# Attention, token mixing and gated MLP on one core: the last unit's raw result turned between two halves of theta's second tile, and an earlier place for normalise in four groups

## What was changed

On VectorE, in the groups with g % 6 == 5 (5, 11, 17, 23), normalise is issued before the two maxima of the group instead of behind them. On TensorE, behind the attention, the 12 matmuls of theta's second tile are cut into two halves of 6, and turn_o of the last unit stands between them; turn_x of the last unit stands behind the second half, ahead of theta(2), where it stood between theta(2) and theta(3) before. The wait for the last exponentials stays ahead of theta(2). The operations and their number are the same.

```diff
             def group(g):
 
+                if g % 6 == 5:
+                    normalise((g - 5) // 2)
                 for m in (2 * g, 2 * g + 1):
                     maxima(m)
                 if g % 2 == 1:
-                    if g >= 5:
+                    if g >= 5 and g % 6 != 5:
                         normalise((g - 5) // 2)
                     weights((g - 3) // 2)
                 for m in (2 * g - 2, 2 * g - 1):
@@ TensorE
-            def x_times_theta(t):
-                for c in range(KC):
+            def x_times_theta(t, blocks=range(KC)):
+                for c in blocks:
                     mm = product(theta_ps(t), xth[x_set(t)][:, c, :], xtl[x_set(t)][:, c, :], th_hi[:, c, :],
                                  th_lo[:, c, :], c == 0, c == KC - 1)
                 return mm
@@ TensorE, behind the last group
             for m in (ALL - 2, ALL - 1):
                 times_v(m)
             turn_x(UNITS - 2)
-            theta(1)
+            pe.wait_ge(s_xtl[1], 1)
+            x_times_theta(1, range(0, KC // 2))
             turn_o(UNITS - 1)
+            x_times_theta(1, range(KC // 2, KC)).then_inc(s_theta[1], 1)
+            turn_x(UNITS - 1)
             pe.wait_ge(s_exp, 2 * ALL)
-            theta(2)
-            turn_x(UNITS - 1)
-            theta(3)
+            for t in range(2, 4):
+                theta(t)
```

## The program it belongs to

```python
# attention: batch 2, heads 8, seq 768, head_dim 64; 4 sinks, window 128
scores = scale * q @ k.T                      # kept: sinks, and 0 <= i - j < 128
a = exp(scores - max); a = a / (sum(a) + 1e-9)
x = (a @ v), heads side by side               # (2, 768, 512)
# token mixing
theta = x @ w_theta
zr, zi = x * cos(theta), x * sin(theta)
y = w_tok_r @ zr + w_tok_i @ zi               # over the 768 tokens
u = x + y
x = u + max(u @ w_ch, 0)
# gated MLP
h = max(x @ w_in, 0); u, v = halves of h
v = layer_norm(v)
out = (u * (w_spatial @ v + b_spatial)) @ w_out
```

## Baseline

| what | value |
| --- | --- |
| median of 3 runs | 426.42 us |
| profiled execution, its own time | 426.09 us |
| its span in the trace | 424.3 us |
| TensorE matmul busy | 407.2 us (96%) |
| VectorE busy | 211.7 us (50%) |
| ScalarE busy | 173.9 us (41%) |
| GpSimd busy | 187.0 us (44%) |
| granted TensorE clock, mean | 0.996 of full speed |

### One profiled run, no edit

How to read it: one execution, slowest core, us unless ns; L and a number is a source line. 1 busy time by engine, 2 the same in 40 slices (tenths; PEclk the granted TensorE clock), 3 DMA queues, 4 the chain that set the end, 5 groups by cost and what they waited for, 6 DMA issues and landing times.

```text
span 424.3 us, 6948 instructions
## 1 busy us (share of the span) xinstructions
PE 407.2 (96%) x2616; PEld 359.8 (85%) x2616; DVE 211.7 (50%) x432; ACT 173.9 (41%) x440; POOL 187.0 (44%) x135
## 2 busy tenths in 40 slices
PE   3999999999999799999999999999999999999996
PEld 2788888878788799999999878878878799999885
DVE  5677777766599952332237465166154113314221
ACT  4677878783596432332230053243132301101220
POOL 3958889992004668756642000000000565343442
PEclk9999999999999989999999999999999999999999
DMA  8567553100001100050000420000011000000222
GB/s 245 217 216 272 192 190 128 45 2 2 5 0 42 59 2 0 2 198 2 0 2 0 169 92 0 2 0 1 0 26 73 2 0 2 0 0 0 99 100 99
DMA packets 9986, 26.35 MB, mean 62 GB/s; under 512 B 1248, under 2 KB 2528, under 8 KB 9952
## 3 DMA queue, kind: packets, MB, share of 16 engines
q1 hardware_dynamic: 8592, 21.71, 14.8%
q0 software_dynamic: 1072, 4.19, 3.0%
q10 hardware_dynamic: 288, 0.00, 0.0%
HBM read 22.76 MB, written 3.15 MB: 61 GB/s over the span
## 4 chain that ended last, share of the span: by engine, by line
PE 83%; DVE 9%; ACT 5%; issue 1%; DMA 1%; SPq 0%; ACTq 0%; DVEq 0%
PE ps L1138 22%; PE ps L1140 21%; PE ps L1139 21%; PE ps L1193 7%; PE ps L1160 5%; PE ps L1170 3%; PE ps L1208 1%; PE ps L1201 1%; DVE cos_sb L1027 1%; DVE ps L1008 1%; DVE sin_sb L1011 1%; DMA k_raw<-in_k_t 1%; DVE sin_sb L1015 1%; DVE ps L867 1%; DVE neg_max L873 1%
## 5 line engine op out<-in xcount | busy, mean ns | idle before, releaser
L1138 PE MATMUL ps<-tok_hi,zl 128*128 128x384 f32 x192 | 65.0, 338 | 2.6 <-DVE x_t L1033 2.6
L1140 PE MATMUL ps<-tok_hi,zh 128*128 128x384 f32 x192 | 64.7, 337 | 0.0
L1139 PE MATMUL ps<-tok_lo,zh 128*128 128x384 f32 x192 | 64.7, 337 | 0.0
L1033 DVE TENSOR_TENSOR x_t<-ps,x_t 128x768 f32<-128x768 f32 x16 | 15.3, 956 | 56.9 <-PE ps L1140 56.8
L569 ACT ACTIVATE probs<-ps,neg_max 128x132 f32<-128x132 f32 (+1 forms) x96 | 35.3, 380 | 15.7 <-DVE neg_max L873 14.5
L1138 PEld LDWEIGHTS ps<-tok_hi,zl 128*128 128x128 f32 x192 | 36.6, 190 | 3.0 <-DVE x_t L1033 3.0
L542 POOL DMA_DIRECT2D wo_raw<-in_moe_w_out x1 | 0.8, 788 | 86.0 <-PE ps L1140 86.0
L1139 PEld LDWEIGHTS ps<-tok_lo,zh 128*128 128x128 f32 x192 | 36.6, 190 | 0.0
L1140 PEld LDWEIGHTS ps<-tok_hi,zh 128*128 128x128 f32 x192 | 36.5, 190 | 0.0
L510 POOL TENSOR_TENSOR zl<-cos_sb,zh 128x768 fp32r<-128x768 f32 x8 | 17.6, 2206 | 42.4 <-ACT zh L702 42.4
L537 POOL TENSOR_TENSOR vl<-vn_sb,vh 128x768 fp32r<-128x768 f32 x8 | 19.6, 2445 | 37.2 <-ACT vh L752 37.2
(11 more groups left out here) (141 smaller groups left out, 1091.0 us busy)
## 6 DMA issues: line engine op xcount, KB each, us to landing
tok_raw<-in_w_tok SPq DMA_DIRECT2D x6, 768.0 KB, 6.0
v_raw<-in_v_p SPq DMA_DIRECT2D x8, 384.0 KB, 2.9
out<-o_sb SPq DMA_DIRECT2D x12, 256.0 KB, 2.0
k_raw<-in_k_t SPq DMA_DIRECT2D x7, 394.0 KB, 4.6
q_raw<-in_q_t SPq DMA_DIRECT2D x7, 384.0 KB, 3.8
sp_raw<-in_w_sp SPq DMA_DIRECT2D x3, 768.0 KB, 6.3
in_raw<-in_moe_w_in POOLq DMA_DIRECT2D x1, 2048.0 KB, 8.2
th_raw<-in_moe_w_theta SPq DMA_DIRECT2D x1, 1024.0 KB, 7.6
```

Of the source, the lines that this page charges most:

```text
L1138: pe.matmul(dst, w_lo, m_hi, start=first, stop=False)
L1139: pe.matmul(dst, w_hi, m_lo, start=False, stop=False)
L1140: return pe.matmul(dst, w_hi, m_hi, start=False, stop=last)
```

## Timing with the edit

The edit saved 0.55% of the run time.

The changed kernel took 423.91 us, the median of 6 runs (423.24 to 424.49), against 426.48 us for the kernel before in the same job (6 runs, 425.16 to 426.64). The ratio is 0.9945, with a 95% interval of 0.9929 to 0.9962: 2.3 us faster (426.48 x 0.0055), small but outside the noise; the two medians differ by 2.6 us. The interval reaches from 0.38% to 0.71%, so whether the gain is over 0.5% is likely and not certain. The profiled execution took 423.46 us, its span is 421.7 us (before 424.3 us).

The account below looks back on a forecast made before the run. The prediction took TensorE, busy 96% of the span, to bound the kernel in nearly every stage; 0.9 us in the groups plus 2.4 us at the last unit gave 3.3 us, from 426.4 to 423.1 us, range 421.8 to 425.0 us.

Parts of the forecast that it names:

- larger term: Last unit and token stage: an earlier theta chain removes TensorE's 2.6 us wait for add_y(0), of which 2.4 us is kept.
- the larger chance: Whole kernel: faster by over 0.5%, chance 0.80, against 0.18 for within 0.5% and 0.02 for slower.
- Normalise ahead of the maxima: Groups 5, 11, 17, 23: TensorE's 0.38 us wait for normalised x goes; 0.3 us in each of the first three, 0.9 us.
- The brake that the prediction named: The four groups: ScalarE's copy of the probabilities becomes the next limit, leaving 0.3 us in three groups, nothing in the last.
- The last unit's x_t is complete: Last unit: normalise starts near 103.9, copy_x near 105.7 and VectorE's theta chain near 107.5, 2.9 us earlier.
- A shift of 2.9 us covers this: Token stage: the chain's earlier start carries through to add_y(0), covering TensorE's 2.6 us stand; 2.4 us kept.
- the way to slower: VectorE and GpSimd operations collide anew and stretch the chain, later maxima delay copies; stall grows 1 us, 427.4 us, chance 0.02.
- The two terms were added: Whole kernel: 0.9 us from the groups plus 2.4 us from the last unit, 3.3 us, from 426.4 to 423.1 us.
- TensorE's work is unchanged: Token stage: theta's products feed the chain early enough, TensorE's work stays the same, and everything behind should only shift.

## Afterwards

### Why the prediction was right in time and wrong in its larger term

The time was predicted at 423.1 us in a range of 421.8 to 425.0; it came to 423.91 us, faster by 0.55% where over 0.5% was given the larger chance. The sum of 3.3 us was 0.9 us in four groups and 2.4 us at a stall in the token stage, where TensorE waits for add_y(0), the end of VectorE's theta chain. The main cause of the measured gain is different: about half is TensorE's own path, shorter by four waits for normalise and by a gap ahead of the fifth theta tile. The two profiled executions, counted from the first turn_o, show it: TensorE's token stage starts 1.18 us earlier, the stall is 0.25 us shorter, and the stretch behind it 1.50 us shorter, as the clock fell there before and not after. That is 2.93 us, of which 0.27 us went in a later first turn_o. The last term differs from run to run: at equal clock the change gave 1.6 to 2.1 us. That the forecast met the time with its larger term wrong is in part luck.

- **Normalise ahead of the maxima removes a wait in groups 5, 11, 17 and 23, worth 0.9 us.** Right in mechanism, somewhat too large. With normalise moved and nothing else, the kernel was 0.5 to 0.6 us faster at equal clock, and TensorE's token stage started 0.67 us earlier. The waits for normalise in front of turn_x, 1.2 us in four groups before, are gone from the list of TensorE's waits in the changed kernel. The brake that the prediction named, ScalarE's copy of the probabilities, is there too: in group 23 TensorE's wait for it grew from 0.66 to 1.03 us.
- **The last unit's x_t is complete, and VectorE's theta chain starts, 2.9 us earlier.** Right: the chain began at 107.33 instead of 110.38 us.
- **"A shift of 2.9 us covers this", so the 2.6 us stall ahead of add_y(0) goes, 2.4 us kept.** This step failed. The stall shrank from 2.64 to 2.38 us. The prediction took VectorE as busy with its own chain only and carried the shift through unchanged; but from 134 us on the chain's speed is GpSimd's. A pair of clamps, which bound the reduced angle, grew from 2.16 to 3.56 us and the product behind them stayed at 2.60 us (0.76 and 0.95 us elsewhere in the same chain), both ending behind GpSimd's operations. Those moved by only 1.17 us, since in the changed kernel they stand behind a transfer's issue that waits for the end of theta on TensorE; add_y(0) moved by the same 1.17 us. With GpSimd's six splits of token weights (a cast and a subtraction each) moved behind later turns and nothing else changed, the product took 0.95 us, the stall vanished, and the changed kernel took 420.89 us. The kernel before with the same move had no stall either, at 422.37 us, with its chain starting as late as ever. So this half of the change does not remove the stall and is not needed for that, and the row from which this could be read stood in the trace of before: the product of 2.61 us beside a GpSimd subtraction. The prediction used it as the way to slower and not as what already set the chain's pace.
- **The two terms were added: 0.9 + 2.4 = 3.3 us.** The sum does not hold by its own numbers either. While TensorE waits for add_y(0), its third token block cannot start earlier by more than the chain's start does, 2.9 us; and with TensorE itself 0.9 us earlier, the chain would have had to come 3.5 us earlier to end a stall of 2.6 us. So even with the shift carried through whole, 2.9 us was the most.
- **TensorE's work is unchanged.** Right, and there was a bonus that was not counted. The kernel before had a gap ahead of the fifth theta tile, where the rest of x arrived just as TensorE ran out of work (idle 0.30 us); with x_t complete early there is none. With the turn order changed and normalise left, the kernel was 0.8 us faster at equal clock, of which its trace shows 0.26 us at the start of the token stage and 0.24 us at the stall.
- **The clock was left out of the sum.** Behind the stall TensorE's clock fell to half for some 3 us (the dip) in most runs of the kernel before: 30 of 35, by their mean granted clock; 26 of them, in one job, give 426.52 us with the fall against 425.07 us at full clock, so 1.45 us. It fell in 3 of 6 runs of the changed kernel (424.43 against 423.46 us), and in none of 25 runs of the four kernels with GpSimd's splits moved, which have no stall. At equal clock the change gave 1.6 us (425.07 less 423.46) to 2.1 us (426.52 less 424.43), figures of two jobs set side by side, and the difference of the medians, 2.6 us, holds a share of fewer dips. Whether the dip is rarer behind 2.38 us than behind 2.64 us at all is not settled: the kernel with the turn order alone stood 2.39 us and dipped in 8 of 10 runs, so with 6 runs the rarity may be chance.

The overestimate of the stall (0.25 us measured for 2.4 us) was partly made up by TensorE's own path (1.18 us for 0.9 us) and by the clock, which is why the time lies in the range with one of the two terms wrong.

The Trainium skill, page "SBUF — State Buffer", section "Who interferes with whom", has VectorE and GpSimd share one pair of SBUF ports as an exclusive lock: a tensor_scalar in a two-port mode contends for it, and so does a tensor_tensor with both inputs in SBUF beside a GpSimd instruction that reads SBUF; whoever issues first holds the pair for the whole instruction and the other blocks. This case's traces agree in the main: the clamps (SBUF to SBUF) and the product (both inputs in SBUF) end just behind GpSimd's operations, while VectorE's additions with one input in PSUM (L1010) kept their 1.28 us for two beside GpSimd's zl. That the clamps run in a two-port mode is not shown by any row. The order is not that of the page in one place: the first clamp of the changed kernel started at 133.93, ahead of zl at 134.38, and yet ended behind zl; GpSimd was issuing ch_raw until 134.36, and what held the clamp until then is not shown.

### What to carry to other kernels

Before you carry an early start through a chain, look for operations in it that take longer than their twins elsewhere in the same trace; an operation of 2.6 us whose twins take 0.95 us is paced by a neighbour, and the chain leaves that place with the neighbour and not earlier. If so, move the neighbour: moving six pairs of off-path GpSimd operations out of the way was worth 2.6 us on the changed kernel at full clock, and the early start alone 0.8 us. On the kernel before, that move alone went from 426.57 to 422.37 us, more than the whole change gave. Where two shifts meet at one wait, do not add them: what waits gains no more than what it waits for. And price a TensorE stall with what may follow it: here 2.6 us of waiting were followed in six runs of seven by a stretch at half clock that cost another 1.45 us.

### What the runs showed of the hardware

- VectorE's operations between SBUF operands waited for GpSimd's. The same product took 0.95 us alone and 2.60 us beside a GpSimd subtraction, and the pair of clamps 0.76, 1.53, 1.78, 2.93 or 3.56 us by what GpSimd ran beside it. It goes both ways: a GpSimd cast that takes 0.82 us elsewhere took 1.56 us beside VectorE's product (150.44 in the changed kernel). Between two back-to-back computations of GpSimd one VectorE operation got in each time (behind zl, behind the cast, behind the subtraction), so a string of them lets the chain through at one step each. Between the issue of ch_raw and zl, 0.02 us apart, none did, though a clamp had started.
- TensorE, busy without a break, then idle 2.4 to 2.6 us, came back at the full clock or fell to the lower of its two levels (granted 0.50, 1.2 GHz) within the first matmuls: at once behind 2.60 us in the kernel with normalise alone, some 0.6 us later in the kernel with the turn order alone. It stayed low for about 3 us of full work. The same kernel did it in some runs and not in others.
